# Attention and two MLPs in one kernel: third buffers, stores in quarters, small operations moved to GpSimd and ScalarE, and new orders at the seams

**Trace summary.** One profiled execution on the slowest core, in us unless ns is written; L12 is line 12 of the kernel. 1 busy time (PEld: TensorE's weight loads), 2 busy tenths in 40 slices (PEclk: granted clock), 3 DMA queues, 4 the chain that ended last, 5 costly groups with the idle time before them and its releaser, 6 DMA issues.

```text
span 984.9 us, 15606 instructions
## 1 busy us (share of the span) xinstructions
PE 908.6 (92%) x6056; PEld 847.5 (86%) x6056; DVE 594.0 (60%) x932; ACT 386.3 (39%) x734; POOL 298.5 (30%) x235
## 2 busy tenths in 40 slices
PE   4866778999989999999997989999899999999998
PEld 2655568899989999999997979998899999999996
DVE  5866873656785666866566556666554447444445
ACT  3655654544342334433234345444322225322221
POOL 5877574666430000200006355850400000000000
PEclk7978877999999999999998989999899999999999
DMA  5788522676745645364430566669564555575511
GB/s 148 213 248 238 169 56 100 255 288 236 276 144 210 222 160 206 118 235 173 181 128 23 192 256 257 256 257 376 222 256 192 207 222 221 219 292 216 224 45 65
DMA packets 45225, 197.01 MB, mean 200 GB/s; under 512 B 3840, under 2 KB 15456, under 8 KB 32096
## 3 DMA queue, kind: packets, MB, share of 16 engines
q1 hardware_dynamic: 41120, 166.66, 47.2%
q0 software_dynamic: 4032, 29.36, 7.7%
HBM read 139.90 MB, written 56.10 MB: 199 GB/s over the span
## 4 chain that ended last, share of the span: by engine, by line
PE 72%; issue 7%; POOL 7%; DVE 6%; DMA 4%; ACT 3%; SPq 0%; DVEq 0%; POOLq 0%; ACTq 0%
PE banks L754 38%; PE banks L822 16%; PE banks L938 14%; DMA qk<-in_k_dram 3%; DVE x_op L1263 1%; DMA win_raw<-in_moe_w_in_dram 1%; PE banks L709 1%; DVE g_parts L1333 1%; POOL prob L537 1%; PE banks L732 1%; POOL mid L570 1%; DVE x_all L1349 1%; ACT prob_d L974 1%; ACT win L996 1%; POOL v_four L530 1%
## 5 line engine op out<-in xcount | busy, mean ns | idle before, releaser
L754 PE MATMUL banks<-x_op,pair 128*128 128x384 f32 x1512 | 281.0, 338 | 5.0 <-DVE cg_sum L1426 2.7
L754 PEld LDWEIGHTS banks<-x_op,pair 128*128 128x128 f32 x1512 | 269.0, 190 | 13.6 <-DVE cg_sum L1426 3.0
L822 PE MATMUL banks<-g_parts,mid 128*128 128x384 f32 x1152 | 229.5, 338 | 13.8 <-DVE x_all L1349 11.9
L822 PEld LDWEIGHTS banks<-g_parts,mid 128*128 128x128 f32 x1152 | 203.0, 189 | 18.4 <-DVE x_all L1349 15.2
L754 PE MATMUL banks<-x_op,win 128*128 128x384 f32 x1008 | 205.7, 340 | 3.1 <-ACT c_sum L1032 3.0
L754 PEld LDWEIGHTS banks<-x_op,win 128*128 128x128 f32 x1008 | 181.0, 192 | 4.4 <-issue 3.1
L938 PE MATMUL banks<-wout,p_parts 128*128 128x512 f32 x648 | 164.7, 395 | 4.3 <-DVE x_all L1451 2.6
L1349 DVE TENSOR_TENSOR x_all<-banks,x_all 128x384 f32<-128x384 f32 x168 | 92.7, 555 | 84.8 <-PE banks L822 84.5
L938 PEld LDWEIGHTS banks<-wout,p_parts 128*128 128x128 f32 x648 | 120.6, 188 | 25.7 <-DVE x_all L1451 3.0
L1451 DVE TENSOR_TENSOR x_all<-banks,x_all 128x512 f32<-128x512 f32 x90 | 61.8, 689 | 110.8 <-PE banks L938 110.8
L584 POOL DMA_DIRECT2D wout<-kept_out x12 | 6.5, 540 | 224.4 <-PE banks L938 224.4
(11 more groups left out here) (93 smaller groups left out, 1025.9 us busy)
## 6 DMA issues: line engine op xcount, KB each, us to landing
pair<-kept_pair SPq DMA_DIRECT2D x24, 1792.0 KB, 10.9
win<-kept_in SPq DMA_DIRECT2D x16, 1792.0 KB, 7.3
kept_pair<-pair SPq DMA_DIRECT2D x12, 1792.0 KB, 11.4
mid<-kept_mid POOLq DMA_DIRECT2D x16, 1024.0 KB, 5.1
kept_in<-win SPq DMA_DIRECT2D x8, 1792.0 KB, 8.1
wout<-kept_out POOLq DMA_DIRECT2D x12, 1024.0 KB, 11.4
kept_mid<-mid SPq DMA_DIRECT2D x8, 1024.0 KB, 7.0
kept_out<-wout SPq DMA_DIRECT2D x6, 1024.0 KB, 16.2
```

The costliest lines, as they stand in the source:

```text
L754: mm = pe.matmul(bk[:, 0:T], weights[:, w, p - 1, kk, :], x_op[:, p - 1, x, kk, :], start=(first and kk == 0 and a == 0), stop=(last and k ...
L822: mm = pe.matmul(bk[:, 0:T], w[:, wp, f, m * P:(m + 1) * P], g[:, gp, 2 * f + t, :], start=(f == 0 and a == 0), stop=(f == 1 and a == 2))
```

**Old kernel.**

- median of the three runs: 987.69 us
- profiled execution: 986.66 us, span 984.9 us
- PE busy: 908.6 us (92%)
- DVE, ACT, POOL busy: 594.0, 386.3, 298.5 us
- mean granted TensorE clock: 0.958
- moved by DMA: 197.01 MB

**Task.**

```
# attention: q, k, v of (4, 8, 576, 64); scale = 1/8
q_d, k_d, v_d = means over groups of 4 tokens              # 144 tokens
out_d   = softmax(scale * q_d @ k_d.T) @ v_d
out_up  = repeat(out_d, 4 along the tokens)
scores  = where(|i - j| < 4, scale * q @ k.T, -1e9)
x       = (out_up + softmax(scores) @ v) as (2304 tokens, 512)
# first MLP, w_in (512, 2048), w_out (2048, 512)
h = x @ w_in;  x = (h - tanh(h)) @ w_out
# second MLP, w_gate, w_val (512, 1536), w_out (1536, 512)
out = (sigmoid(x @ w_gate) * (x @ w_val)) @ w_out
```

**Modification.** It gives `qk`, `prob` and `prob_d` a third buffer. To make room, `prob` and `prob_tr` now lie where slot 2 of the `win` ring is, so the raw load of chunk 2 stands on SP behind the end of attention. The early stores are cut into quarters, spread over steps 5 to 14. `down_bias` goes to ACT, `denominators` to POOL. The preparing of chunks 0 and 1 moves from before the loop into it. At the seams `x_sums` moves to an earlier step, `x_high` and `x_low` of operands 4 and 3 to the step after the seam, and `plain_high` of the last matrix behind two sigmoids, its load ahead of the stores of the pair.

```
-        qk = [high.tile(f"qk{i}", [P, 2, S]) for i in range(2)]
-        prob = [high.tile(f"prob{i}", [P, PROBS + 4]) for i in range(2)]
+        third = Room(RING + 2 * WIN_BYTES, RING + 3 * WIN_BYTES)
+        qk = [high.tile(f"qk{i}", [P, 2, S]) for i in range(3)]
+        prob = [third.tile(f"prob{i}", [P, PROBS + 4]) for i in range(3)]
...
-        prob_tr = [low.tile(f"prob_tr{i}", [HALF, 2, REST]) for i in range(2)]
+        prob_tr = [third.tile(f"prob_tr{i}", [HALF, 2, REST]) for i in range(2)]
...
@@ sync, load_qk
-                wait(sp, s_sl, u - 1)
-                wait(sp, s_down, u - 1)
+                wait(sp, s_sl, u - 2)
+                wait(sp, s_down, u - 2)
+            def keep_early(dst, src, ready, count, quarter):
+                n = src.shape[1] // 4
+                sp.wait_ge(ready, count)
+                sp.dma_start(dst[:, quarter * n:(quarter + 1) * n], src[:, quarter * n:(quarter + 1) * n]).then_inc(s_early, 16)
@@ sync, the attention loop
             load_qk(0)
+            load_v_four(0)
             load_qk(1)
-            load_v_four(0)
-            load_raw(0)
+            load_qk(2)
             for u in range(UNITS):
-                if u + 2 < UNITS:
+                if 3 <= u + 2 < UNITS:
                     load_qk(u + 2)
                 load_v(u)
                 if u + 1 < UNITS:
                     load_v_four(u + 1)
...
-                if u == 4:
-                    keep_win(0)
-                if u == 6:
-                    keep_mid(0)
-                if u == 8:
-                    keep_win(1)
-                if u == 10:
-                    load_raw(2)
+                if 5 <= u < 9:
+                    keep_early(kept_in[0], flat_f32(win[0][:, :, :, :, :]), s_wlo, 1, u - 5)
+                if 9 <= u < 13:
+                    keep_early(kept_in[1], flat_f32(win[1][:, :, :, :, :]), s_wlo, 2, u - 9)
+                if 13 <= u < 15:
+                    keep_early(kept_mid[0], flat_f32(mid[0][:, :, :, :]), s_mlo, 1, 2 * (u - 13))
+                    keep_early(kept_mid[0], flat_f32(mid[0][:, :, :, :]), s_mlo, 1, 2 * (u - 13) + 1)
             sp.wait_ge(s_x, UNITS)
+            load_raw(2)
@@ sync, second MLP
                 if m < Q2:
+                    load_raw_out(m)
                     keep_pair(m)
-                    load_raw_out(m)
@@ gpsimd
+            def denominators(u):
+                pool.wait_ge(s_sum, u + 1)
+                pool.wait_ge(s_exd, 4 * (u + 1))
+                wait(pool, s_inv, u)
+                pool.tensor_scalar(row_den[:, :], row_sum[:, :], EPS, None, ALU.add).then_inc(s_den, 1)
-            weight_sums(0)
-            weight_low(0)
             for t in range(UNITS + 1):
                 if t > 0:
+                    denominators(t - 1)
                     value_sums(t - 1)
                     normalise(t - 1)
                 if t == 2:
+                    weight_sums(0)
+                if t == 4:
+                    weight_low(0)
+                if t == 5:
                     plain_low(0)
-                if t == 4:
+                if t == 6:
                     weight_sums(1)
-                if t == 5:
+                if t == 8:
                     weight_low(1)
...
-                if n == Q1 - 2:
-                    x_sums(1)
+                if n % Q1 == 3:
+                    x_sums(n // Q1 + 1)
...
                 if n == N1 - 1:
                     weight_sums(Q1)
+                if n % Q1 == Q1 - 1:
+                    x_last_sum(n // Q1 + 1)
+                if n == N1 - 1:
                     weight_sums(Q1 + 1)
                     weight_low(Q1)
-                if n % Q1 == Q1 - 1:
-                    x_last_sum(n // Q1 + 1)
-                if n % Q1 == Q1 - 1 and n < N1 - 1:
-                    x_sums(n // Q1 + 2)
@@ scalar
+            def down_bias(u):
+                act.wait_ge(s_mxd, u + 1)
+                wait(act, s_exd, 4 * u)
+                act.activation(neg_max[0:HALF, :], row_max[0:HALF, 2 * SLOTS:COLS], ACT.Copy, scale=-SCALE / FACTOR ** 2).then_inc(s_neg, 1)
@@ scalar, second MLP, step m
                 p_high(m, 0)
+                sigmoid(m, C21)
+                sigmoid(m, C12)
                 if m < Q2:
                     plain_high(Q1 + m)
-                sigmoid(m, C21)
-                if last:
-                    x_high(s, 4)
-                sigmoid(m, C12)
-                if last:
-                    x_high(s, 3)
@@ vector
             def shift_local(u):
                 dve.wait_ge(s_mx, u + 1)
-                wait(dve, s_tr, 2 * (u - 1))
+                wait(dve, s_tr, 2 * (u - 2))
```

More of the change, by code:

```diff
@@ L198, in attention_and_mlps @@
         B_NEXT = 6
-        s_qk = [sem(f"qk_loaded{i}") for i in range(2)]
+        s_qk = [sem(f"qk_loaded{i}") for i in range(3)]
         s_v = [sem(f"v_loaded{i}") for i in range(2)]
@@ L1059, in first_quad @@
                 last, s = n % Q1 == Q1 - 1, n // Q1 + 1
+                first = n % Q1 == 0 and n > 0
                 if n > 0:
@@ L1065, in first_quad @@
                     x_high(s, 1)
+                if first:
+                    x_high(s - 1, 4)
                 if skip < 2:
@@ L1069, in first_quad @@
                     x_high(s, 7)
+                if first:
+                    x_high(s - 1, 3)
                 copy_c(n, C21)
@@ L1169, in _ @@
                 last, s = m % Q2 == Q2 - 1 and m < N2 - 1, NS + m // Q2 + 1
+                first = m % Q2 == 0 and m > 0
                 if m > 0:
@@ L1266, in _ @@
             dve.memset(zeros_b[:, :], 0.0).then_inc(s_zeros, 1)
-            for i in range(2):
+            for i in range(3):
                 dve.memset(prob[i][:, PROBS:PROBS + 4], 0.0).then_inc(s_cols, 1)
@@ L1285, in _ @@
                     down_max(t)
-                    down_bias(t)
                 if t >= 1:
-                    denominators(t - 1)
                     inverses(t - 1)
@@ L1355, in first_quad @@
                 g_low(n - 1, 1)
+                add_block(n - 2, 5)
                 if last:
                     x_low(s, 1)
-                add_block(n - 2, 5)
+                if first:
+                    x_low(s - 1, 5)
+                add_block(n - 2, 6)
                 if last:
@@ L1374, in first_quad @@
                 g_tile(n, C22)
+                if last:
+                    x_low(s, 6)
                 add_c(n, C21)
-                if last:
-                    x_low(s, 2)
                 add_block(n - 1, 1)
@@ L1383, in first_quad @@
                 add_block(n - 1, 3)
+                if last:
+                    x_low(s, 2)
             write_x(UNITS - 1)
@@ L1409, in _ @@
                 add_block(N1 - 1, i)
+            x_low(NS, 4)
+            x_low(NS, 3)
             def add_c2(m, i, v_):
@@ L1463, in _ @@
                     x_low(s, 6)
+                if first:
+                    x_low(s - 1, 4)
                 add_rows(m - 1, 1)
                 gated(m, C11)
+                if first:
+                    x_low(s - 1, 3)
                 add_c2(m, C22, 0)
```

110 lines of the change are left out of this document (54 added, 56 removed).

**Predicted.** PE was taken as full in both MLPs and patchy in attention, so edits pay only where PE waits. Attention 12.0, less 8.3, plus 5.0 + 8.8 + 6.9 gave 24.4 us: 986.7 to 962.3, range 951 to 977.

**Effect.** The kernel now needs 2.7% less time.

The changed kernel takes 959.77 us (median of 4 runs, 958.58 to 961.42). The kernel before, run beside it, takes 987.62 us (984.03 to 988.19). The ratio is 0.9732, 95% interval 0.9704 to 0.9761: 27.9 us less, where 24.4 were forecast. The profiled execution took 958.83 us, with a span of 956.8, so the two spans differ by 28.1 us.

What follows compares the result with a forecast made beforehand.

Steps and rivals of the forecast that it cites:

- The start: Start of attention: the first row sum no longer waits for an exponential behind a weight rounding, gain 5.6 us.
- Units 1 to 11: Attention: third `prob` removes the shift's wait for PE, ten units fall from 82.0 to 72.4 us, gain 9.6.
- The floor: Units 1 to 11: POOL's work, 72.4 us, sets the time; rival with POOL's extras hidden: 6.0 us units, 950, 14%.
- Units 11 to 15: End of attention: `down_bias` on ACT costs 1.2 us and `x_sums` ahead of `denominators` 2.0, loss 3.2.
- The first step of the MLP: After the last `write_x`: PE waits for chunk 2's late load and ACT's rounding of it, loss 8.3 us.
- The seams of the first MLP: Both seams: moving `x_sums` to step 3 and the operand work later gains 5.0 us, ends 3.2 and 6.2.
- The seam between the MLPs: Before the second MLP: tanh no longer waits for POOL's last sum, gain 8.8 us, ends 5 and 9.8.
- m = 5 to 6: Second MLP: `wout_raw` loads ahead of the stores, so ACT's wait goes, gain 6.9 us, ends 4 and 7.0.
- the fixed cost of a store: Rival, DMA queue: each store costs a fixed time, nine more give 980 with 2.0 us each or 988; chance 3%.
- The ring from the landing of k: Rival, attention: loads of k form a loop over two units, 996.4 us at a 16 us landing; chance 4%.
- POOL and the queue would add up: Rival, units 1 to 11: POOL's waits and weight work add, units stay at 8.2 us, 972 us; chance 13%.
- The stalls come back: Rival, seams: stalls return one step later, half of 20.7 us, giving 973 us; chance 10%.

Runs made afterwards that it cites:

- e3: Changed kernel with the waits of two buffers for `prob` and `prob_d` instead of three: 965.71 us, ratio 0.9798.
- e4: Changed kernel with the loads of q and k waiting as if they had two buffers: 958.86 us, ratio 0.9728.
- e6: Changed kernel with POOL normalising only one of the four parts of `prob_d`: 953.64 us, ratio 0.9685.
- e12: Changed kernel with the edits of e10, e2 and e8, plus q and k loads issued ahead of `v_four`: 949.13 us, against 949.22 without this last edit.
- e10: Changed kernel with ACT's rounding of chunk 2 behind step 1's second copy and of chunk 3 at the end of step 1: 953.78 us, ratio 0.9680.
- e2: Changed kernel with `x_sums` at step 5 instead of 3 in the first group of tokens: 957.52 us, ratio 0.9724.
- e8: Changed kernel with `x_low` of operand 5 behind the last adds at the seam between the MLPs: 958.41 us, ratio 0.9724.
- e5: Changed kernel with the three early stores whole again, at steps 5, 9 and 13: 961.97 us, ratio 0.9769.

**Why the prediction was right, and where its terms were off.**

**The start** was right: the exponential no longer waits, 4.87 us for 5.6.

**Units 1 to 11** came out at 71.39 for 72.4, but the reason given holds only in part, and that the two numbers lie so close is luck. The mechanism removed was the right one: with two buffers of `prob` and `prob_d` the shift waits 18.1 us for PE again, and 5 to 6 us of the median are lost (e3). That the third `qk` does nothing was borne out (e4). The floor was not. The step that failed is "POOL is the highest, and its list has no room". POOL was busy 64.4 us, not 72.4, and idled 7.0. Both chunks' sums fell in the stretch as counted, but its four operations take 4.51 us a unit and not 4.96, `x_sums` did only two of its three adds there (3.6 us for 5.1), and what overlaps in POOL's records makes up another 2.7. The number was right by two errors against each other: 8.0 us too much work, and 7.0 of idle time that was counted as none. Also, kernels with the same attention take 69.85 to 76.45, so no forecast to 1 us could have been confirmed here. The prediction's own signs disagree on this: it wants POOL idle for less than 10 us and calls itself wrong if POOL idles at all. What sets the pace instead stays open. With 10.8 us less work on POOL the time fell by 6.1 (e6), and DVE's waits for k could be handed to POOL without a gain (e12). Both fit a loop over POOL's sums, SP's queue and two landings, and neither shows it to be the only one. For `denominators` the price was 0.25 us, between the bounds, near the 0.17 taken.

**Units 11 to 15** were forecast as a loss of 3.2, and 1.92 were gained. The two terms (1.2 for `down_bias` on ACT, 2.0 for `x_sums` ahead of `denominators`) can't be seen. `down_bias` on ACT takes 0.19 us, where 0.24 was taken. With the small operations back on DVE that stretch was not shorter but 3.6 longer, 0.9 above the longest of the same attention. Small moves in this stretch were below what one profile can tell, and should have been put at zero with a range.

**The first step of the MLP** was right in mechanism and size: 7.95 us for 8.3. It was taken as the price of the shared room. It is so only in part: 5.8 us come back when ACT's roundings stand elsewhere (e10). The remark that the 30 products might run at half clock for longer went the other way: they took 7.10 us at a clock of 0.75, after 8.04 at 0.65 before.

**The seams of the first MLP** gave 6.19 for 5.0, the upper end. But `x_sums` at step 3 was costed at nothing but a possible block of DVE. The step that failed is "it falls on a step with no `x_low`": POOL was the queue to look at. A chunk's sums, the rounding and a tanh stand behind it, 2.79 us, which e2 gives back.

**The seam between the MLPs** gave 5.33 for 8.8, near the lower end of 5. ACT's wait went as forecast. What was late next was not `val_low(0)` alone but `x_low` 5, stretched to 3.17 us ahead of an add, and e8 shows 2.7 us of the missing 3.5 there, 1.0 of it the waits themselves and 1.6 the low clock behind them. The forecast had counted both kinds in its 9.8 us (6.97 idle, and 13.23 for products that take 10.40 at the beat), and took all of it as gone.

**m = 0 and 1** gave 2.72 that no term held: PE's wait for an add went from 2.7 to 1.8, 0.9 for a sigmoid went, and the 30 products behind took 7.04 us at a clock of 0.76 for 7.88 at 0.67. **m = 5 to 6** gave 6.97 for 6.9.

Of the rivals, the fixed cost of a store fails: nine more stores did not slow the units, and whole stores were not faster (e5). The prediction takes 2.0 us for it from the Trainium skill ("DMA: Bandwidth & Descriptors", section "Anatomy of one DMA"), which gives them there for DMAs that GpSimd issues; these stores go out from SyncE. The ring from the landing of k fails too: its longest piece in the chain was 6.40 us, 9.09 over all kernels with the same attention, and not 15. Units of 8.2 us, by which POOL and the queue would add up, and of 6.0, the floor, both lie outside what these kernels show (7.0 to 7.6). "The stalls come back" was right in small: 2.8 of the 20.7 us.

**What to carry to other kernels.**

When room is freed by delaying a load, price the whole list behind the first instruction that waits for it: 5.8 of 8 us of that price here was the order on ScalarE, not the load. A wait that is put off within one list tends to come back one step later, so move every instruction of its kind that comes soon after. Before a resource is called the floor, look for its idle time: POOL, busy for 90% of the stretch, was one part of what set the pace, and 10.8 us less work on it gave 6.1. Before a stretch of one profile is compared with another, find out how far it spreads in kernels that are equal there: here by 6.6 us, more than most effects that were sought. And when PE's stop is priced, look at the clock behind it: it was 1.6 us beside a wait of 2.12.

**What the runs showed of the hardware.**

- A VectorE subtraction of 128x768 with both inputs in SBUF took 0.95 us alone and 3.17 beside GpSimd's low part of 4.05 us. The factor of 3.3 in an instruction that adds wait behind was the largest unforeseen item at that seam.
- A stop of PE can cost twice. Behind a wait of 10.39 us 30 products took 7.10 us at a mean granted clock of 0.75, behind 0.86 us they took 5.47 at 1.00. Behind 2.12 us 24 products took 6.03 at 0.72. But behind waits of 1.76 and 1.75 us the same 30 products took 7.04 us at 0.76 in one kernel and 5.48 at 1.00 in another.
- Raising PE's granted clock in attention from 0.81 to 0.95 by products of zeros left units 1 to 11 where they were (71.34 and 71.39 us) and the median no lower (961.21 and 959.77), the time of the added products included.
- Outside attention the profiles of different kernels agree to 0.5 us over 394, while in attention equal code took 69.9 to 76.5 us for units 1 to 11 and ended between 141.2 and 145.1.
